# One doubled table of powers, second buffers for keys, products and scores, and a reordered opening in a linear-attention and expert kernel

### What does this kernel compute?

```python
# stage 1: decayed linear attention; BATCH 4, HEADS 8, SEQ 768, HD 48
for t in range(S):
    kt, vt, rt = k[:, :, t], v[:, :, t], r[:, :, t]
    cur = einsum('bhd,bhe->bhde', u[None] * kt, vt)
    y[:, :, t] = einsum('bhd,bhde->bhe', rt, state + cur)
    state = w[None, :, :, None] * state + einsum('bhd,bhe->bhde', kt, vt)
# stage 2: x is y by tokens (3072 x 384); w1, w2, w3 are 384 x 768
x = maximum(maximum(x @ w1, x @ w2), x @ w3) @ w_out
# stage 3: 8 experts, the noisy top 2 for each token
for e in range(8):
    for j in range(2):
        mask = top2[:, j] == e
        out[mask] += top2_w[mask, j, None] * (maximum(x[mask] @ ew1[e], 0) @ ew2[e])
```

### Which lines change?

1. Tables. Before, three tables (wq, wkn, and wk out of wkn) are built by seven doublings, each with two products and two squarings in between, and are then scaled by three full products of 128x512. After, the reciprocal and seven squarings come first, each on both w and 1/w at once. Then one array that holds wq and wk is doubled seven times from start values that already have the scale in them. wkn is one product after that.
2. r\*k\*u. Before, VectorE makes r\*k and GpSimd multiplies by u. After, VectorE does both in four `scalar_tensor_tensor` of 128x128 (`own_products`), in all chunks.
3. Buffers. k_hat, rku and scores get a second buffer; rk is gone.
4. The opening. Chunks 0 to 2 are interleaved on all engines. Chunk 1's scores use PSUM banks 1 and 2, its diagonal part bank 0, and the transposes of y use banks 1, 2 and 0. ScalarE copies wu_nat out of PSUM instead of VectorE.
5. Loads. r of chunks 0 to 2 is loaded from ScalarE's queue, and the first three pieces of the stage 2 weights are issued after all three chunks instead of after each.
6. In a period, the transposes of rku are a function of their own (`own_sums`), in the same place.

```diff
+        powers = sb("powers", [P, LEVELS + 1, 2, PAIRS], where=turn1)
+        w_sb, w_dec = powers[:, 0, 0, :], powers[:, LEVELS, 0, :]
+        tables = sb("tables", [P, 2, PAIRS, CH], where=turn1)
+        wq, wk = tables[:, 0], tables[:, 1]
-        k_hat = sb("k_hat", [P, PAIRS, CH], where=turn1)
+        k_hat = [sb(f"k_hat{i}", [P, PAIRS, CH], where=turn1) for i in range(2)]
-        rk = sb("rk", [P, PAIRS, CH], where=turn1)
-        rku = sb("rku", [P, PAIRS, CH], where=turn1)
+        rku = [sb(f"rku{i}", [P, PAIRS, CH], where=turn1) for i in range(2)]
-        scores = sb("scores", [P, PAIRS, 2, CH], where=turn1)
+        scores = [sb(f"scores{i}", [P, PAIRS, 2, CH], where=turn1) for i in range(2)]
...
@@ SyncE: loads
-                for raw, src in ((k_raw, kT), (r_raw, rT)):
+                for raw, src in ((k_raw, kT),) if known(g, BS) else ((k_raw, kT), (r_raw, rT)):
...
                 load_turned(0, c)
                 load_keys(0, c)
                 load_values(0, c)
-                load_piece(c)
+            for q in range(BS):
+                load_piece(q)
...
@@ GpSimd
             keys(0, 0)
-            own_products(0, 0)
+            keys(0, 1)
             pool.wait_ge(nat_ok, 1)
             new_state(0, 0)
-            for c in range(1, BS):
-                prepare(0, c)
-                own_values(0, c - 1)
-            own_values(0, BS - 1)
+            own_values(0, 0)
+            keys(0, 2)
+            new_state(0, 1)
+            own_values(0, 1)
+            new_state(0, 2)
+            own_values(0, 2)
...
@@ VectorE: tables
-            n = 1
-            while n < CH:
-                own.settle()
-                if n == MID:
-                    own(dve.tensor_copy(inv_mid, inv))
-                    own(dve.tensor_tensor(last, up, wkn[:, :, 1], ALU.mult))
-                own(dve.tensor_tensor(wkn[:, :, n:2 * n], wkn[:, :, 0:n], along(n, 1), ALU.mult))
-                own(dve.tensor_tensor(wq[:, :, n:2 * n], wq[:, :, 0:n], along(n, 0), ALU.mult))
-                own.settle()
-                own(dve.tensor_tensor(inv, inv, inv, ALU.mult))
-                own(dve.tensor_tensor(up, up, up, ALU.mult))
-                n *= 2
...
-            dve.tensor_tensor(wk[:, :, :], wkn[:, :, :], along(CH, 3), ALU.mult).then_inc(tab_ok, 1)
-            dve.tensor_tensor(wq[:, :, :], wq[:, :, :], along(CH, 2), ALU.mult).then_inc(tab_ok, 1)
-            dve.wait_ge(tab_ok, 1)
-            dve.tensor_tensor(wkn[:, :, :], wkn[:, :, :], along(CH, 4), ALU.mult).then_inc(tab_ok, 1)
+            own(dve.reciprocal(powers[:, 0, 1, :], w_sb))
+            for l in range(LEVELS):
+                own.settle()
+                own(dve.tensor_tensor(powers[:, l + 1, :, :], powers[:, l, :, :], powers[:, l, :, :], ALU.mult))
+            own(dve.tensor_copy(tables[:, 0, :, 0], powers[:, LEVELS - 1, 1, :]))
+            own(dve.tensor_tensor(tables[:, 1, :, 0], powers[:, LEVELS - 1, 0, :], powers[:, 0, 1, :], ALU.mult))
+            for l in range(LEVELS):
+                n = 1 << l
+                own.settle()
+                own(dve.tensor_tensor(flat[:, :, n:2 * n], flat[:, :, 0:n],
+                                      powers[:, l, :, :].rearrange("p a (q b) -> p (a q) b", b=1).to_broadcast([P, 2 * PAIRS, n]), ALU.mult))
...
+            def own_products(b, cc):
+                c, g = cc % BS, chunk(b, cc)
+                if not known(g, 2):
+                    dve.wait_ge(own_mm, g - 1)
+                for p in range(PAIRS):
+                    ins = dve.scalar_tensor_tensor(rku[cc % 2][:, p, :], r_raw[:, c, p, :], u_sb[:, p:p + 1], k_raw[:, c, p, :],
+                                                   ALU.mult, ALU.mult)
+                ins.then_inc(rku_ok, 1)
...
@@ VectorE: the opening, its new order
+            queries(0, 0)
+            dve.tensor_tensor(wkn[:, :, :], wk, w_dec..., ALU.mult).then_inc(tab_ok, 1)
+            own_products(0, 0)
+            queries(0, 1)
+            masks(0, 0)
+            own_products(0, 1)
+            own_weights(0, 0)
+            states(0, 0)
+            masks(0, 1, 1)
+            queries(0, 2)
+            own_products(0, 2)
+            rows_of_y(0, 0)
+            own_weights(0, 1, 0)
+            states(0, 1)
+            masks(0, 2)
+            rows_of_y(0, 1)
+            own_weights(0, 2)
+            split_y_low(0, 0, 1)
+            split_piece_low(0)
+            states(0, 2)
+            rows_of_y(0, 2)
+            split_y_low(0, 1, 2)
+            split_y_low(0, 2, 0)
...
@@ ScalarE: the opening
+            for c in range(BS):
+                act.wait_ge(r_clear, c + 1)
+                ...                      # r of chunk c, four act.dma_start
+            act.wait_ge(nat_mm, 1)
+            act.activation(wu_nat[...], ps[0][...], ACT.Copy).then_inc(nat_ok, 1)
             act.wait_ge(const_ok, 1)
+            fade(0, 1)
             split_piece_high(0)
-            fade(0, 1)
-            split_y_high(0, 0, 7)
+            fade(0, 2)
+            split_y_high(0, 0, 1)
...
@@ TensorE: the opening
+            products(0, 0)
+            pe.wait_ge(tab_ok, 2)
+            ...                          # the four transposes of wkn
+            own_sums(0, 0)
+            products(0, 1, 1)
+            outputs(0, 0)
+            pe.wait_ge(nat_ok, 1)
+            own_sums(0, 1, 0)
+            products(0, 2)
+            outputs(0, 1)
+            own_sums(0, 2)
+            turn_y(0, 0, 1)
+            outputs(0, 2)
+            turn_y(0, 1, 2)
+            turn_y(0, 2, 0)
```

More of the change, by code:

```diff
@@ L36 @@
 MID = CH // 2
+LEVELS = CH.bit_length() - 1
 DM = HEADS * HD
@@ L415, in keys @@
                 pool.wait_ge(rk_in[c], 128 * (2 * b + cc // BS + 1))
[L417 to L428, removed]
+                if not known(g, 2):
+                    pool.wait_ge(s_mm, 2 * g - 2)
+                pool.tensor_tensor(k_hat[cc % 2][:, :, :], k_raw[:, c, :, :], wk, ALU.mult).then_inc(khat_ok, 1)
             def new_state(b, cc):
@@ L593, in _ @@
                 dve.memset(r_raw[:, c, :, :], 0.0).then_inc(r_clear, 1)
-            own(dve.memset(wq[:, :, 0:1], 1.0))
-            own(dve.memset(wkn[:, :, 0:1], 1.0))
             for n in range(3):
                 own(dve.memset(ps[n][:, WO:512], 0.0))
+            own(dve.memset(shift[:, :], 0.0))
             dve.wait_ge(w_in, 32)
-            up, inv, inv_mid, last, last_n = (powers[:, n, :] for n in range(5))
-            def along(n, row):
-                return powers[:, row, :].rearrange("p (h a) -> p h a", a=1).to_broadcast([P, PAIRS, n])
@@ L606, in _ @@
-            own(dve.reciprocal(inv, w_sb[:, :]))
-            own(dve.tensor_copy(up, w_sb[:, :]))
-            own(dve.memset(shift[:, :], 0.0))
-            n = 1
-            while n < CH:
-                own.settle()
-                if n == MID:
-                    own(dve.tensor_copy(inv_mid, inv))
-                    own(dve.tensor_tensor(last, up, wkn[:, :, 1], ALU.mult))
-                own(dve.tensor_tensor(wkn[:, :, n:2 * n], wkn[:, :, 0:n], along(n, 1), ALU.mult))
-                own(dve.tensor_tensor(wq[:, :, n:2 * n], wq[:, :, 0:n], along(n, 0), ALU.mult))
+            flat = tables[:, :, :, :].rearrange("p a q t -> p (a q) t")
@@ L647, in masks @@
                     dve.wait_ge(s_mm, 2 * g + n + 1)
[L648 to L651, removed]
+                    if n == 0 and not known(g, 2):
+                        dve.wait_ge(y_mm, g - 1)
+                    dve.tensor_tensor(scores[cc % 2][:, :, n, :],
+                                      ps[bank + n][:, :].rearrange("j (n i) -> j n i", i=CH),
                                       after[:, :].rearrange("j (a i) -> j a i", a=1).to_broadcast([P, 4, CH]),
@@ L901, in _ @@
             queries(0, 0)
-            dve.wait_ge(nat_mm, 1)
-            dve.tensor_copy(wu_nat[:, :, :, :], ps[0][:, :].rearrange("j (q h d) -> j q h d", q=PAIRS, h=2)[:, :, :, 0:HD]).then_inc(nat_ok, 1)
+            dve.tensor_tensor(wkn[:, :, :], wk, w_dec.rearrange("p (q a) -> p q a", a=1).to_broadcast([P, PAIRS, CH]),
+                              ALU.mult).then_inc(tab_ok, 1)
+            own_products(0, 0)
+            queries(0, 1)
             dve.wait_ge(const_ok, 1)
             masks(0, 0)
+            own_products(0, 1)
             own_weights(0, 0)
-            queries(0, 1)
             states(0, 0)
+            masks(0, 1, 1)
+            queries(0, 2)
+            own_products(0, 2)
             rows_of_y(0, 0)
[L910 to L913, removed]
+            own_weights(0, 1, 0)
             states(0, 1)
+            masks(0, 2)
             rows_of_y(0, 1)
-            masks(0, 2)
             own_weights(0, 2)
-            split_y_low(0, 1, 7)
+            split_y_low(0, 0, 1)
             split_piece_low(0)
@@ L1147, in period @@
                 x_out(i, 2)
+            for c in range(BS):
+                act.wait_ge(r_clear, c + 1)
+                for h in range(2):
```

(46 more changed lines are left out.)

41 lines of the change are left out of this document (14 added, 27 removed).

### What did one profiled run look like?

One profiled execution on the slowest core, in us unless ns is written; L12 is line 12 of the kernel. 1 busy time (PEld: TensorE's weight loads), 2 busy tenths in 40 slices (PEclk: granted clock), 3 DMA queues, 4 the chain that ended last, 5 costly groups with the idle time before them and its releaser, 6 DMA issues.

```text
span 931.2 us, 20056 instructions
## 1 busy us (share of the span) xinstructions
PE 890.4 (96%) x7114; PEld 869.9 (93%) x7115; DVE 440.1 (47%) x992; ACT 256.8 (28%) x462; POOL 405.0 (43%) x406
## 2 busy tenths in 40 slices
PE   3799999999999999999899999999999999999996
PEld 2799999998999899998899999999999999999996
DVE  7565363736554464736443462352625334252322
ACT  1242232222222132234314241231414231241211
POOL 5343544426263554433444454353444345244343
PEclk9699999999999999999999999999999999999999
DMA  7675222122122221022114512415133152522132
GB/s 180 154 244 168 60 61 61 48 64 56 40 65 62 62 52 36 2 95 86 44 35 171 188 41 63 166 50 185 56 120 133 52 186 86 182 57 81 27 85 63
DMA packets 94982, 85.40 MB, mean 92 GB/s; under 512 B 51994, under 2 KB 84450, under 8 KB 94912
## 3 DMA queue, kind: packets, MB, share of 16 engines
q1 hardware_dynamic: 68784, 31.92, 13.4%
q0 software_dynamic: 12096, 25.69, 9.0%
q10 hardware_dynamic: 14032, 26.84, 8.1%
HBM read 69.55 MB, written 21.15 MB: 97 GB/s over the span
## 4 chain that ended last, share of the span: by engine, by line
PE 47%; DMA 3%; issue 2%; POOL 1%; ACT 1%; DVE 1%; another core or an unknown queue 0%; POOLq 0%; ACTq 0%; DVEq 0%; SPq 0%
PE ps L1289 15%; PE ps L1290 15%; PE ps L1291 15%; PE ps L1328 2%; DMA xg<-x_rows,ent 2%; DMA ent<-lists 1%; DMA e_raw<-ew 0%; POOL xg L553 0%; DMA prev<-out,ent 0%; DVE w1l L898 0%; POOL prev L569 0%; POOLq L87 0%; ACT xgh L1116 0%; ACT L1091 0%
## 5 line engine op out<-in xcount | busy, mean ns | idle before, releaser
L1289 PE MATMUL ps<-xgh,w1h 128*128 128x256 f32 (+1 forms) x648 | 183.4, 283 | 1.5 <-DVE xgl L964 1.1
L1290 PE MATMUL ps<-xgl,w1h 128*128 128x256 f32 (+1 forms) x648 | 183.4, 283 | 1.3 <-issue 1.1
L1291 PE MATMUL ps<-xgh,w1l 128*128 128x256 f32 (+1 forms) x648 | 183.4, 283 | 0.1
L1289 PE MATMUL ps<-yh,wh 128*128 128x384 f32 x432 | 149.9, 347 | 6.0 <-ACT hmax L1077 2.3
L1167 ACT ACTIVATE gh<-ps 128x512 fp32r<-128x512 f32 x108 | 64.3, 598 | 319.3 <-PE ps L1291 276.8
L1290 PE MATMUL ps<-yl,wh 128*128 128x384 f32 x432 | 146.1, 338 | 0.3 <-issue 0.3
L1291 PE MATMUL ps<-yh,wl 128*128 128x384 f32 x432 | 146.1, 338 | 0.0
L1289 PE MATMUL ps<-w2h,gh 128*128 128x384 f32 x408 | 138.7, 340 | 0.0
L1290 PE MATMUL ps<-w2l,gh 128*128 128x384 f32 x408 | 136.4, 334 | 0.0
L1291 PE MATMUL ps<-w2h,gl 128*128 128x384 f32 x408 | 136.4, 334 | 0.0
L969 DVE SCALAR_TENSOR_TENSOR gl<-ps,gh 128x512 fp32r<-128x512 f32 x108 | 73.2, 690 | 121.8 <-ACT gh L1167 114.4
(11 more groups left out here) (170 smaller groups left out, 1552.4 us busy)
## 6 DMA issues: line engine op xcount, KB each, us to landing
ew_raw<-ew ACTq DMA_DIRECT2D x28, 768.0 KB
v_sb<-vN SPq DMA_DIRECT2D x24, 192.0 KB, 3.0
wraw<-moe_w SPq DMA_DIRECT2D x8, 576.0 KB, 6.0
out<-zrow SPq DMA_DIRECT2D x1, 4608.0 KB, 17.7
x_rows<-x_sb ACTq DMA_DIRECT2D x8, 576.0 KB
kn_sb<-kN SPq DMA_DIRECT2D x20, 192.0 KB, 2.8
k_raw<-kT SPq DMA_DIRECT2D x48, 72.0 KB, 1.9
r_raw<-rT SPq DMA_DIRECT2D x48, 72.0 KB, 2.0
```

The costliest lines, as they stand in the source:

```text
L1289: pe.matmul(o, ah, bh, start=start, stop=False)
L1290: pe.matmul(o, ah, bl, start=False, stop=False)
L1291: return pe.matmul(o, al, bh, start=False, stop=stop)
```

### What were the times without the change?

| | |
|---|---|
| median of 3 runs | 934.51 us (932.83 to 935.34) |
| the profiled execution, its own time | 933.35 us |
| its span in the profile | 931.2 us |
| TensorE (PE) busy | 890.4 us, 96% of the span |
| VectorE (DVE) busy | 440.1 us, 47% |
| GpSimd (POOL) busy | 405.0 us, 43% |
| ScalarE (ACT) busy | 256.8 us, 28% |
| DMA queues | 85.40 MB, mean 92 GB/s |

### What was expected?

TensorE was taken to set the time, with the opening as the path changed: first stage 2 product 8.5 us earlier, plus part of 1 us of clock, made 9 us less, 925.5 us, range 921.0 to 930.0.

### Did it help?

Run time went down by 0.57%.

The changed kernel takes 927.0 us (median of 12 runs, 925.79 to 930.36) against 932.72 us for the kernel before (12 runs, 928.78 to 935.54). The ratio is 0.9943, with a 95% interval of 0.9926 to 0.9961: faster by 0.57%, which is 5.3 us. The profiled execution of the changed kernel has a span of 924.0 us; it is the fastest of its twelve (925.79 us), so the two traces differ by 7.2 us where the timed runs differ by 5.3. All ratios in this document leave out slow executions, of which there was one: 1094.77 us at a granted clock of 0.749, among the twelve of the kernel with single buffers.

What follows compares the result with a forecast made beforehand.

Steps and rivals of the forecast that it cites:

- The total: 9 us less: Whole kernel: 8.5 us from an earlier first stage 2 product plus part of 1 us of clock, giving 925.5 us.
- Tables near 7.5 us, first queries 4 to 5 us earlier: Opening: tables ready near 7.5 us, so the first queries start 4 to 5 us before the old 12.31 us.
- ScalarE's table load of 1.28 us enters the path: Opening: ScalarE's copy of wu_nat comes first there, adding the 1.28 us load; first outputs only 1.5 to 2 us earlier.
- Chunk 1's update at 18 to 19 us, then VectorE as the limit with 18.6 us of work from 10.5 us, first product at about 31.5: Opening: update moves from 24.46 us, then VectorE limits; first stage 2 product moves from 40.06 us, minus 8.5 us.
- Everything after it is a fixed amount of TensorE work and should shift as a whole.: After the first stage 2 product: remaining TensorE work is fixed, so all of it moves earlier with that product, 8.5 us.
- A denser opening wins 1 us of clock back: Opening: granted clock was 0.50 over 37 to 45 us; denser work may win 1 us of it back.
- What the change does inside a period hardly counts.: Periods: VectorE gets about half a microsecond more per chunk, GpSimd about one less, both in slack.
- The other side, 0.5 us of delay for each of 21 chunks: Later chunks: longer VectorE work delays masks and maxima TensorE needs, 10.5 us in all, ending at 936; slower given 0.03.

### Why was the prediction right on the direction and the range, and wrong on where the gain is?

The main cause of the measured 5.3 us, as far as the runs show one, is that the blocks behind the opening became shorter, and this hangs on the product r\*k\*u having left GpSimd. With that product alone put back on GpSimd in the periods, the kernel took 935.73 us, 1.0008 of the kernel before: the whole gain was gone. It is not the 9.7 us by which the opening became shorter. In the two traces the end of the first block of 384 tokens is at 99.8 us before and 100.6 us after, so all of those 9.7 us were gone by then. Six further blocks, the second to the seventh, then took 2.4 us less (306.0 us for 308.5), with TensorE idle 1.4 us for 2.8.

The opening's part is nonetheless needed: with the loads of r alone put back on SyncE's queue the gain was gone too (1.0012), TensorE stood 13.3 us, and the first block ended at 107.2 us. The first block of the kernel before varies by itself. With ScalarE's order alone changed, or with r alone on the second queue, its first product was at 40.02 us and the block ended at 101.8 and 101.7, where a stretch of half clock from about 87 to 91 us was added that the kernel's own trace doesn't have. So the opening nets about 1 us at best, less than one trace can fix.

These two parts, 2.4 us and up to 1 us, are less than the 5.3 us. The traces hold 2.0 us more in the eighth block, where the kernel before ran for a while at half clock and the changed one did not. But five kernels with the changed kernel's periods ran into that stretch as well, so it can't be credited to the change from one trace. The rest of the difference lies in the experts, whose instructions did not change. The remainder of the 5.3 us is therefore not located.

- **The total: 9 us less.** Measured 5.3 us less by the ratio, and 927.0 us, inside the range of 921 to 930.
- **Tables near 7.5 us, first queries 4 to 5 us earlier.** Right: 7.42 for 12.31. But the new tables alone, in the kernel before, moved its first stage 2 product by 3.5 us and its time not at all (1.0012).
- **ScalarE's table load of 1.28 us enters the path.** Wrong: it ran at 7.28 us, while ScalarE still waited for TensorE, and the copy of wu_nat started at 12.49, within 0.04 us of the end of its transposes at 12.45. The first update was 2.0 us earlier all the same (14.53 for 16.49).
- **Chunk 1's update at 18 to 19 us, then VectorE as the limit with 18.6 us of work from 10.5 us, first product at about 31.5.** Nearly right: 19.40 and 30.35, with VectorE busy 17.79 of the 19.85 us in between (10.5 to 30.35).
- **"Everything after it is a fixed amount of TensorE work and should shift as a whole."** This is the step that failed. TensorE's first hidden product was not what the rest waited for. ScalarE's copy of it stood in program order behind the split of the fourth weight piece, which landed at 40.36 us. The piece was late since SyncE issued the loads of three more chunks before it. TensorE stood 5.2 us and then ran at half clock until about 48 us. From the first product to the end of the first block the same 517 products took 70.2 us for 59.8, with 6.2 us more of idle time and 4.3 us more of busy time. The kernel before had the same order, but its TensorE came 9.7 us later and found the copy in time. With the split moved behind the copy the kernel took 0.9917 of the kernel before, with the piece loaded earlier 0.9894, with both 0.9889, and with all later pieces moved likewise 0.9871 (923.36 us), without any wait for that copy in the first block. Of these four only the first is not clear of the changed kernel's 0.9943. The same move of the split in the kernel before gave nothing (0.9991).
- **A denser opening wins 1 us of clock back.** Wrong for the first block, where the same products cost 4.3 us more of busy time: the half level showed from about 31 to 34 us, from 42 to 48, and once more from 85 to 89 us in the changed kernel's trace. From 80 to 100 us the kernel before shows none. The Trainium skill, "TensorE: Matmul & The Clock Gate", Part 1, gives two levels, 1.2 GHz after idle and 2.4 GHz after sustained work. The traces agree on the levels, with 0.50 and 1.00; but the stretch from 85 us began after an idle time of only 0.59 us. Over whole executions the mean granted clock of the changed kernel was 0.989 and that of the kernel before, in the jobs of the experiments, 0.986 to 0.988. What this is worth was not tried.
- **"What the change does inside a period hardly counts."** Wrong: it made the periods shorter. The argument was from shares of busy time (VectorE 152.31 of 280 us). But the change took out a wait across two engines: GpSimd no longer stands until VectorE's r\*k of the new block before it stores the routing entries of the last one. In one block of the traces those stores began 1.4 us after the old block's last copy and not 7.8 us after it, VectorE's next mask was not held for 4.2 us, and TensorE lost its waits for VectorE's maxima (1.5 us before). VectorE itself was busy less, not more: 151.49 us for 152.31 from 175 to 455 us.
- **The other side, 0.5 us of delay for each of 21 chunks.** It did not come. With the product moved to VectorE alone, in the kernel before, the time was 1.0014 of it (0.9987 to 1.0040), far from the 10.5 us.

The forecast came near by two errors that partly cancel: the opening's 9.7 us was counted as gain and mostly lost, and a gain in the periods was not counted. That the measured time lay inside the range owes much to luck.

The move to VectorE alone, in the kernel before, gave nothing, and its trace shows two reasons. Its first product came 3.3 us earlier and met the same wait for ScalarE's copy, 3.1 us, so that the first block ended at 102.1 us. And in two later blocks VectorE stood 1.5 and 2.0 us right before r\*k\*u, so that TensorE was idle 5.1 us from the second to the eighth block, as in the kernel before. Why it stood there is open; the changed kernel does not at these two places, with one buffer or with two.

### What carries over to other kernels?

When an opening is made shorter, ask of each engine's queue what stands in program order before the first thing that the main loop needs, and when that will be ready; a copy that frees a bank should never stand behind work on data that is not yet there. The loads are the same case: what matters is the place in the issuing queue of the piece that is needed next. The Trainium skill, "Trainium Kernel Development and Optimization", Key Constraints, says that issuing from several engines only saves issue time; here that was twelve issues of about 0.47 us, and taking them out of SyncE's queue was needed for the whole 0.57%. And slack by busy share says nothing of a wait that chains two engines: taking the chain away, by giving one engine both steps, can pay even when that engine's part of the work becomes longer (1.14 us for 0.69 in each chunk here). Before a few microseconds between two traces are put down to a change, compare the granted clock stretch by stretch: a single stretch at half clock made 2 us of difference between kernels with the same code.

### What did the runs show of the hardware that was not expected?

- TensorE's half clock came back after idle times, but not each time: at 86.8 us the kernel before stood 0.59 us and kept full clock, the changed kernel stood 0.59 us at the same point of its program, at 84.5 us, and then ran 85 to 90 us at a mean of 0.66. At that clock a stretch of 5 us does the work of 3.3, so one such stretch costs 1.7 us (an estimate from the 0.66). Over the 12 timed executions of the changed kernel the granted clock went from 0.985 (930.36 us, the slowest) to 0.992.
- VectorE idled 4.2 us (kernel before) and 5.5 us (GpSimd's product put back) ahead of a mask, nearly all of it with the scores done, until within 1.3 us of the end of the last of six indirect stores on GpSimd. Where the stores were over before VectorE came to the mask, in the changed kernel, there was no such wait. That the stores are the cause was not tried.
- Small operations on VectorE took 0.69 and 0.90 us in place of 0.17 and 0.21 when a product on GpSimd ran beside them. These are the rows of the kernel with the product back on GpSimd, and then of the changed one:

```profile
226.22 0.69 DVE L746 TENSOR_TENSOR best<-best 128x3 f32<-128x3 f32 x1
...
227.01 0.90 DVE L749 TENSOR_TENSOR onehot<-entry_f,eids 128x48 f32<-128x48 f32 x1
```

```profile
222.97 0.17 DVE L735 TENSOR_TENSOR best<-best 128x3 f32<-128x3 f32 x1
...
223.25 0.21 DVE L738 TENSOR_TENSOR onehot<-entry_f,eids 128x48 f32<-128x48 f32 x1
```
